# Moving small operations of a two-block MLP kernel between pairs and engines

## The edit

Six things change.

- In a pair that ends with transpose batches, down units stand between and behind the batches, and fewer behind the up products.
- The layer norm's statistics are taken row tile by row tile in the first pair of the next group, and its moments, scales and normed tiles are made in the second pair; before, all statistics stood at the end of the second pair and the normed tiles at the end of the third.
- GpSimd makes five of the seven low parts of each group's input, VectorE the first two.
- The last part of the token mixing of batch 1 (twelve three-matmul products) runs between the seven up products of pair 0, and the transposes of the first group stand ahead of it.
- The transposes of the next group move to other pairs (the table BATCHES_AT), and GpSimd's sums of inputs to earlier ones (T_AT).
- VectorE's low part of the down weights comes one step later in a pair, and some SBUF buffers change places.

```diff
 KB = 3
-PAD = 640
+PAD = 16
 AHEAD = 3
...
 PRODUCTS = ((B11, A11), (T2_, 3 + S2), (B21, A12), (T3_, 3 + S3), (T1_, 3 + S1), (T4_, A22), (B22, 3 + S4))
-DOWNS_AFTER = (2, 2, 2, 2, 1, 1, 2)
+DOWNS_AFTER = {0: (2, 2, 2, 2, 1, 1, 2), 2: (2, 2, 1, 1, 1, 1, 1, 1, 2), 3: (2, 1, 1, 1, 1, 1, 1, 1, 1, 2)}
 UNITS = [(t, f) for t in range(NT) for f in range(2)]
 BATCHES = ((0, 0), (0, 1), (1, 0), (1, 1), (2, 1), (3, 1), (2, 0), (3, 0))
-BATCHES_AT = ((2, 2, 2, 2, 0, 0), (0, 0, 2, 3, 3, 0), (0, 0, 2, 2, 2, 2, 0, 0), (0,) * 8)
-T_AT = (4, 5, 6)
+BATCHES_AT = ((0, 2, 2, 2, 2, 0), (0, 0, 3, 3, 2, 0), (0, 0, 2, 2, 2, 2, 0, 0), (0,) * 8)
+T_AT = (4, 4, 5)
+DVE_IN = 2
 LATE_IN = 4
...
             den = sb(a, "den", [P, 2, GT, 2])
+            x_split = sb(a, "x_split", [P, B, 2, NT, DM], F32R)
             tok_stage = sb(a, "tok_stage", [P, S])
             tok_w = sb(a, "tok_w", [P, 2, TOK_CH, S], F32R)
-            x_split = sb(a, "x_split", [P, B, 2, NT, DM], F32R)
             h_tok = sb(a, "h_tok", [P, 2, 2, DM], F32R)
...
             u3 = sb(b_, "u3", [P, HN])
+            up_odd = sb(b_, "up_odd", [P, 2, 7, 2 * P], F32R)
+            raw_down = sb(b_, "raw_down", [P, 2, 2, DM])
+            c_raw = sb(b_, "c_raw", [P, 3, HN])
             hidden = sb(b_, "hidden", [P, 2, 2, 2, S], F32R)
             pad = sb(b_, "pad", [P, PAD])
-            up_odd = sb(b_, "up_odd", [P, 2, 7, 2 * P], F32R)
-            raw_down = sb(b_, "raw_down", [P, 2, 2, DM])
             down_w = sb(b_, "down_w", [P, 2, 2, 2, DM], F32R)
             to_turn = sb(b_, "to_turn", [P, NT, DM])
-            c_raw = sb(b_, "c_raw", [P, 3, HN])
 
...
         in_low = sem("in_low")
+        in_low_pool = sem("in_low_pool")
         up_done = sem("up_done")
...
 
+                tt = nc.gpsimd.tensor_tensor
                 if g:
-                    pool.wait_ge(in_low, 7 * g)
-                tt = nc.gpsimd.tensor_tensor
+                    pool.wait_ge(in_low, DVE_IN * g)
                 pool.wait_ge(in_copied, 8 * g + 4)
...
                 pool.wait_ge(t_made, 4 * g + 2)
+                if g == 0:
+                    low_input(0, 2)
                 tt(t_in[:, 2], blk(1, 1), blk(0, 1), ALU.subtract).then_inc(t_made, 1)
                 pool.wait_ge(t_made, 4 * g + 3)
+                if g == 0:
+                    low_input(0, 3)
+                    low_input(0, 4)
                 pool.wait_ge(in_copied, 8 * g + 8)
...
                 pool.wait_ge(t_made, 4 * g + 4)
+
+            def low_input(g, i):
+                pool.wait_ge(in_high, 7 * g + i + 1)
+                src = t_in[:, T_OF[i]] if i in T_OF else raw_block(i)
+                nc.gpsimd.tensor_tensor(in_t[:, i, 1], src, in_t[:, i, 0].bitcast(F32), ALU.subtract
+                                        ).then_inc(in_low_pool, 1)
+                pool.wait_ge(in_low_pool, (7 - DVE_IN) * g + i - DVE_IN + 1)
 
...
             sum_inputs(0)
+            low_input(0, 5)
+            low_input(0, 6)
             for q in range(1, NQ):
                 g, j = group_of(q)
+                if j == 0:
+                    for i in range(LATE_IN, 7):
+                        low_input(g, i)
                 if q + 1 < NQ:
...
                     sum_inputs(g + 1)
+                if g + 1 < NGROUP and j == PAIRS_OF[g] - 1:
+                    for i in range(DVE_IN, LATE_IN):
+                        low_input(g + 1, i)
 
...
                 mix_hidden(1, 1, t, score_bank[0])
+            first_batch(2)
+            first_batch(3)
             pe.wait_ge(x_low_end, 2)
...
                     mix_hidden(1, m, t, score_bank[1 - m])
-            first_batch(2)
-            first_batch(3)
-            for t in range(NT):
-                if t == 0:
-                    pe.wait_ge(x_done, 2 * NPAIR)
-                    pe.wait_ge(h_low, 4)
-                if t >= 2:
-                    pe.wait_ge(u_done, NT + t - 1)
-                for m in range(2):
-                    mix_out(t, m, o_bank[t % 2])
-                if t < 4:
-                    first_batch(4 + t)
-
+                first_batch(4 + 2 * m)
+                first_batch(5 + 2 * m)
             def up(q, i):
...
                 use[0] += 1
-                if j == 0:
-                    pe.wait_ge(in_low, 7 * g + i + 1)
+                if j == 0 and i < DVE_IN:
+                    pe.wait_ge(in_low, DVE_IN * g + i + 1)
+                if j == 0 and i >= DVE_IN:
+                    pe.wait_ge(in_low_pool, (7 - DVE_IN) * g + i - DVE_IN + 1)
                 for c in range(2):
...
 
+            def last_mix(t):
+                if t == 0:
+                    pe.wait_ge(x_done, 2 * NPAIR)
+                    pe.wait_ge(h_low, 4)
+                if t >= 2:
+                    pe.wait_ge(u_done, NT + t - 1)
+                for m in range(2):
+                    mix_out(t, m, o_bank[t % 2])
+
             def pair(q):
...
                 units = iter(UNITS)
+                after = DOWNS_AFTER[BATCHES_AT[g][j]]
                 for i in range(7):
...
                     up(q, i)
+                    if q == 0 and i < NT:
+                        last_mix(i)
                     if q:
-                        for _ in range(DOWNS_AFTER[i]):
+                        for _ in range(after[i]):
                             down(q - 1, *next(units))
                 for b in range(BATCHES_AT[g][j]):
-                    if g and turned % 8 == 0 and b == 0:
-                        pe.wait_ge(nat_ready, NT * g)
+                    if turned % 8 == 0 and b == 0:
+                        if g:
+                            pe.wait_ge(nat_ready, NT * g)
+                        else:
+                            pe.wait_ge(u_done, 2 * NT)
                     if b < 2:
...
                     turn_batch(turned + b)
+                    for _ in range(after[7 + b]):
+                        down(q - 1, *next(units))
 
...
                 if g and i == 0:
-                    act.wait_ge(in_low, 7 * g)
-                    act.wait_ge(t_made, 4 * g)
+                    act.wait_ge(in_low, DVE_IN * g)
+                    act.wait_ge(in_low_pool, (7 - DVE_IN) * g)
                 dst, src = raw_in[:, c, h * HN:(h + 1) * HN], batch_bank(k)[:, 0:HN]
...
                 high_hidden(q, 0, product_bank(q, 2)[:, 0:HN])
+                if g in (1, 2) and j == 1:
+                    act.wait_ge(ln_step, LN_STEPS * g)
+                    nc.scalar.activation(dev[:], var[:], ACT.Sqrt).then_inc(dev_done, 1)
                 if q and q + 1 < NQ:
...
                 high_hidden(q, 3, c_raw[:, 2])
-                if g in (1, 2) and j == 1:
-                    act.wait_ge(ln_step, LN_STEPS * g)
-                    nc.scalar.activation(dev[:], var[:], ACT.Sqrt).then_inc(dev_done, 1)
                 for b in range(BATCHES_AT[g][j]):
...
             high_x(2 * NPAIR - 1)
-            copy_batch(1)
+            for k in range(1, 4):
+                copy_batch(k)
+            high_input(0, 0)
             for m in range(2):
+                copy_batch(4 + 2 * m)
                 high_h(1, m, score_bank[1 - m])
-                copy_batch(2 + m)
-            high_input(0, 0)
-            for k in range(4, 8):
-                copy_batch(k)
-            for i in range(1, 7):
+                copy_batch(5 + 2 * m)
+                if m == 0:
+                    high_input(0, 1)
+            for i in range(2, 7):
                 high_input(0, i)
...
 
-            def norm_before(ln):
-
-                dve.wait_ge(mixed, NT * (ln + 1))
-                for j in range(NT):
-                    nc.vector.bn_stats(stats[:, j, :], natural[:, NT * ln + j, :]).then_inc(ln_step, 1)
+            def row_stats(ln, j):
+                dve.wait_ge(mixed, NT * ln + j + 1)
+                nc.vector.bn_stats(stats[:, j, :], natural[:, NT * ln + j, :]).then_inc(ln_step, 1)
+
+            def row_moments(ln):
                 for j in range(NT):
...
 
-            def norm_after(ln):
+            def row_scales(ln):
 
...
                     dve.wait_ge(in_turned, 8 * (ln + 2))
-                for j in range(NT):
-                    nc.vector.tensor_scalar(to_turn[:, j, :], natural[:, NT * ln + j, :],
-                                            moments[:, j, 0:1], r[:, 3, j:j + 1],
-                                            ALU.subtract, ALU.mult).then_inc(nat_ready, 1)
+
+            def normed(ln, j):
+                nc.vector.tensor_scalar(to_turn[:, j, :], natural[:, NT * ln + j, :],
+                                        moments[:, j, 0:1], rstd[:, 3, j:j + 1],
+                                        ALU.subtract, ALU.mult).then_inc(nat_ready, 1)
 
...
                 opening = g > 0 and j == 0
+                normed_group = g in (1, 2)
+                scaling = normed_group and j == 1
+                if q == 0:
+                    add_mixed(1, 0, o_bank[0])
                 dve.wait_ge(up_done, 7 * q + 2)
...
```

(55 more changed lines are left out.)

## The computation

```python
# attention over a window of 15 keys to each side and 24 block summaries, then two MLP blocks
x = attention(q, k, v)                       # B=2, S=768, H*D=512
xt = x.transpose(0, 2, 1)
h = np.maximum(xt @ w_tok1, 0.0) @ w_tok2    # token mixing, 768 -> 256 -> 768
u = x + h.transpose(0, 2, 1)
x = u + np.maximum(u @ w_ch1, 0.0) @ w_ch2   # channels, 512 -> 1536 -> 512
mu = np.mean(x, axis=-1, keepdims=True)
var = np.mean((x - mu) ** 2, axis=-1, keepdims=True)
xn = (x - mu) / np.sqrt(var + 1e-06) * g_ln
return x + np.maximum(xn @ w2_ch1, 0.0) @ w2_ch2   # channels, 512 -> 2048 -> 512
```

## Where the time went without the edit

| | before |
|---|---|
| median of 3 runs | 664.21 us |
| profiled execution | 664.86 us, span 663.1 us |
| TensorE matmuls busy | 598.0 us (90%) |
| VectorE busy | 359.4 us (54%) |
| ScalarE busy | 244.9 us (37%) |
| GpSimd busy | 247.2 us (37%) |
| granted TensorE clock, mean | 0.964 |
| chain that ended last: PE / DVE / ACT / issue | 65% / 18% / 8% / 5% |

### One profiled run, no edit

How to read it: one execution, slowest core, us unless ns; L and a number is a source line. 1 busy time by engine, 2 the same in 40 slices (tenths; PEclk the granted TensorE clock), 3 DMA queues, 4 the chain that set the end, 5 groups by cost and what they waited for, 6 DMA issues and landing times.

```text
span 663.1 us, 8253 instructions
## 1 busy us (share of the span) xinstructions
PE 598.0 (90%) x2976; PEld 513.7 (77%) x2976; DVE 359.4 (54%) x695; ACT 244.9 (37%) x450; POOL 247.2 (37%) x247
## 2 busy tenths in 40 slices
PE   5999998878999899986998798699998999999997
PEld 2777887757888787875787687588887788898896
DVE  5568656283444558654442876523445784444435
ACT  3577655242332235332323532233332633333321
POOL 5464744170333663320334533332227433333300
PEclk9899999898999989988999799889998999999999
DMA  8887540001111011111101111101111111111302
GB/s 230 238 232 217 162 130 2 1 0 64 63 65 63 2 63 64 64 63 64 63 20 46 64 63 64 63 1 64 64 64 63 65 63 65 64 64 63 128 0 96
DMA packets 24896, 50.34 MB, mean 76 GB/s; under 512 B 7596, under 2 KB 7832, under 8 KB 24856
## 3 DMA queue, kind: packets, MB, share of 16 engines
q1 hardware_dynamic: 24304, 49.37, 22.6%
q10 hardware_dynamic: 552, 0.44, 0.3%
HBM read 46.07 MB, written 3.15 MB: 74 GB/s over the span
## 4 chain that ended last, share of the span: by engine, by line
PE 65%; DVE 18%; ACT 8%; issue 5%; POOL 1%; DMA 1%; SPq 0%; DVEq 0%; ACTq 0%; POOLq 0%
PE bank L478 63%; DVE down_w L880 5%; DVE hidden L955 3%; ACT hidden L796 3%; DVE in_t L880 3%; ACT down_w L792 2%; DVE c_raw L1022 2%; DVE c_raw L1028 1%; PE bank L571 1%; DVE c_raw L1036 1%; DVE neg_scores L898 1%; DVE to_turn L993 1%; DMA k_sb<-k_w 1%; ACT probs L723 1%; PE bank L513 1%
## 5 line engine op out<-in xcount | busy, mean ns | idle before, releaser
L478 PE MATMUL bank<-down_w,hidden 128*128 128x512 f32 x1008 | 272.2, 403 | 3.4 <-DVE hidden L955 3.3
L478 PEld LDWEIGHTS bank<-down_w,hidden 128*128 128x128 f32 x1008 | 191.5, 193 | 34.5 <-issue 5.4
L478 PE MATMUL bank<-in_t,up_odd 128*128 128x384 f32 x588 | 124.5, 348 | 10.4 <-DVE c_raw L1022 4.3
L478 PE MATMUL bank<-in_t,up_even 128*128 128x384 f32 x588 | 122.1, 345 | 12.4 <-ACT p L802 5.5
L478 PEld LDWEIGHTS bank<-in_t,up_odd 128*128 128x128 f32 x588 | 108.8, 195 | 22.5 <-issue 9.6
L478 PEld LDWEIGHTS bank<-in_t,up_even 128*128 128x128 f32 x588 | 107.8, 194 | 23.1 <-ACT p L802 6.7
L796 ACT ACTIVATE hidden<-c_raw 128x384 fp32r<-128x384 f32 x84 | 44.2, 527 | 216.6 <-DVE c_raw L1022 118.2
L420 POOL TENSOR_TENSOR up_even<-sums_up,up_even 128x1024 fp32r<-128x1024 f32 x14 | 33.5, 2396 | 158.8 <-ACT up_even L786 158.7
L420 POOL TENSOR_TENSOR up_odd<-sums_up,up_odd 128x1024 fp32r<-128x1024 f32 x14 | 33.6, 2400 | 145.5 <-ACT up_odd L786 145.5
L955 DVE SCALAR_TENSOR_TENSOR hidden<-c_raw,hidden 128x384 fp32r<-128x384 f32 x84 | 59.0, 702 | 48.0 <-ACT hidden L796 48.0
L1003 DVE TENSOR_TENSOR u<-bank,p 128x384 f32<-128x384 f32 x28 | 15.6, 557 | 69.5 <-PE bank L478 68.0
(11 more groups left out here) (87 smaller groups left out, 724.2 us busy)
## 6 DMA issues: line engine op xcount, KB each, us to landing
raw_up<-w_ch SPq DMA_DIRECT2D x28, 512.0 KB, 4.3
raw_down<-w_ch SPq DMA_DIRECT2D x28, 512.0 KB, 3.5
k_sb<-k_w SPq DMA_DIRECT2D x16, 273.0 KB, 4.3
v_own<-v_w SPq DMA_DIRECT2D x8, 390.0 KB, 3.3
q_sb<-q_t SPq DMA_DIRECT2D x8, 384.0 KB, 5.4
v_turned<-v_t SPq DMA_DIRECT2D x8, 384.0 KB, 3.4
out<-natural SPq DMA_DIRECT2D x12, 256.0 KB, 3.1
tok_stage<-w_tok SPq DMA_DIRECT2D x4, 384.0 KB, 3.9
```

The source lines that it names most:

```text
L478: return nc.tensor.matmul(dst, lhs, rhs, start=start, stop=stop, skip_group_check=True)
```

## Timing with the edit

New time over old: 0.969, so faster.

The changed kernel takes 643.92 us (643.48 to 645.15) against 664.27 us (663.83 to 666.57) for the kernel before in the same session; the ratio is 0.969, with a 95% interval of 0.9663 to 0.9716. It is 20.4 us faster. 33 us had been forecast.

A forecast was written before the change was run, and what follows sets the result against it. TensorE was taken to bound the kernel, its matmuls busy 598.0 of 663.1 us, so gaps count. Terms summed 16 + 10 + 7 + 3 - 3 = 33 us, giving 631 us, 621 to 645 in 8 cases of 10.

The forecast's parts named there:

- Layer norm: TensorE's two waits for normed tiles, two for copy p and slow down matmuls behind them: of 20 us, 16 come back.
- Transposes: TensorE's waits for c_raw L1036, c_raw L1028 and raw_in at the transposes: down units cover them, 10 us back.
- Mixing inside pair 0: Output products of the mixing up to pair 1, 28.7 us before: GpSimd's sums and low parts become the limit, 7 us back.
- Group changes: Fewer low inputs on VectorE ahead of c_raw give 3 us.
- new waits: Opening pairs: GpSimd's low parts ahead of its weight sums hold up ScalarE; new waits cost some 3 us.
- the other side: Late GpSimd, slowed VectorE and c_raw delayed in scaling pairs: new waits over 33 us, time 668 us; chance of slower 0.03.

## Review

### Why the prediction was right in direction and too large

The time was forecast at 631 us, within 621 to 645, and came to 643.9 us: faster, as said, but by 20.4 us where 33 were summed. That it stayed inside the range, 1.1 us below the top, was in part luck: a line of the diff that the forecast overlooked gave 12.7 us or more, and a cost put at nothing net took 15.2.

- **The main cause of the gain** is that TensorE waits less for VectorE: VectorE's work moved away from the moments at which TensorE needs a join (VectorE's addition of PSUM products) or a normed tile, and down units cover some of the waits left. With the down units taken out from between the transposes and the 1.65 us low part of the down weights back ahead of the sixth product's join, the kernel took 666.75 us, so these two together are worth 22.8 us. Spreading the layer norm is worth 13.5 us: with it back at its old places the kernel took 657.4 us.
- **The main cause of the shortfall** is GpSimd's new work, the low parts of the inputs, at its place in the queue. With the low inputs of groups 1 to 3 back on VectorE the kernel took 628.7 us, 15.2 us less than the changed kernel. These three terms, with the 1 us by which pair 1 starts later, make 22.8 + 13.5 - 15.2 - 1.0 = 20.1 us, close to the 20.4 measured. But the effects overlap, and the balance leaves out the moved batches and input sums: pair 11 became 5.6 us shorter when the sums left it (3.9 of them remain when the cover and the order are both undone), while pair 10, which they entered, grew by 2.5. No run undoes those moves, so the close agreement proves nothing, and what they are worth stays open.
- **Layer norm: 16 us forecast.** Right, with 13.5 us measured. The waits for normed tiles are gone. The first scaling pair grew from 15.8 to 19.6 us, but with the low inputs back on VectorE it took 16.5, so most of that is not the layer norm's.
- **Transposes: 10 us forecast, from covering them with down units.** Right for a kernel without the other line that repairs the same waits: with the low part of the down weights at its old place the cover is worth 10.1 us (666.75 against 656.64). The prediction passed over the line that moves that low part behind the sixth product's join. With it in place the cover adds only 1.7 us, within the noise; the line itself is worth 12.7 us with the cover and 21.1 without, partly in pairs that have no transposes.
- **Mixing inside pair 0: 7 us forecast.** Wrong in sign: pair 1 starts 1.0 us later than before, and with the mixing ahead of pair 0, and the rest of the change kept, the kernel took 637.5 us, 6.4 us less. The prediction named GpSimd's chain of sums and low parts as the limit there, rightly, but overlooked what hangs on it. ScalarE's copy p of the first product, which the third product needs, stood in its queue behind all seven high inputs, the sixth of which waited 5.0 us for one of GpSimd's sums, and TensorE waited 6.0 us for it. With that copy ahead of the last two high inputs the kernel took 637.6 us.
- **Group changes: 3 us gained and 3 us of new waits forecast.** This term was mis-sized most: taking the low parts back from GpSimd gained 15.2 us, where the sum had them cost nothing. The mechanism named, GpSimd's low parts ahead of its weight sums holding up ScalarE, was the right one. With only those two swapped in GpSimd's queue the kernel took 627.6 us, 16.3 us less. Its price was set too low because a GpSimd operation does not merely come late: while it runs, a VectorE subtraction that reads both inputs from SBUF is held up (2.50 us instead of 0.56), and behind the resulting gap TensorE is slow too (six down matmuls in 2.90 us instead of 1.54).
- **A term that was missing:** GpSimd's sums of the next group's inputs now fall on the end of pairs with transposes. With three of the four moved into an idle stretch of the same pair the kernel took 630.9 us, 13.0 us less. But the kernel before paid for its sums too: the five pairs that hold them in one kernel or the other take 94.9 us before and 95.7 after, so a good part of the 13.0 us was there already. The prediction had "VectorE slows beside it" only in its sentence on the other side.

Four repairs together (low inputs back on VectorE, input sums earlier, the copy p earlier, and the first low input of pair 0 earlier) gave 605.97 us, a further 38 us; with the offload to GpSimd kept and its weight sums put first instead, 608.1 us. So with good orders the offload is neither a gain nor a loss that these runs can show; its place in the queue was the loss.

### What to carry to other kernels

Before moving work to GpSimd, look at what VectorE does in the microseconds in which it will run: here the same GpSimd operations cost 13 to 16 us more or less by their place alone. In a queue that is worked off in order, put what others wait for ahead of what is merely large, and check every queue for a small operation behind one that waits for a slow engine. When summing up a change, price each moved line of the diff, the one-line moves too, and ask which lines repair the same wait: one such line was worth 12.7 us here, and it left 1.7 of the 10.1 us that the rearranged down units give without it.

### What the runs showed of the hardware

**VectorE beside GpSimd.** How long an operation takes VectorE beside GpSimd depends on where its inputs lie. With both in SBUF it can last as long as GpSimd's operation; the joins, which read one from PSUM, took 0.53 to 0.56 us every time in the changed kernel. The layer norm's scale chain shows how little the size matters. This is the version with the earlier input sums, in its pair 7:

```profile
269.72 0.17 DVE L1022 TENSOR_TENSOR rstd<-rstd 128x6 f32<-128x6 f32 x1
269.84 2.40 POOL L422 TENSOR_TENSOR up_even<-sums_up,up_even 128x1024 fp32r<-128x1024 f32 x1 [9.36 <-ACT up_even L824]
269.92 2.34 DVE L1024 TENSOR_TENSOR rstd<-rstd,var 128x6 f32<-128x6 f32 x1
```

An operation on six elements per partition takes 0.17 us, and the next of the same size 2.34 us, because GpSimd's operation began 0.08 us ahead of it. By contrast the row statistics, which read one input from SBUF, took 0.68 us beside GpSimd and without it. It holds the other way too: an input sum of 128x768 on GpSimd took 1.83 us alone and 2.67 when it started under VectorE's 2.40 us subtraction.

**The clock behind a gap.** Waits of about 3 us in TensorE's queue were followed by matmuls at or near the lower of the two clock levels (1.2 and 2.4 GHz): the changed kernel's busy times in three stretches, the second with the 3.06 us wait in it, the third just behind that wait (bounds and length, then busy us and instructions of TensorE's matmuls and loads, VectorE, ScalarE and GpSimd, then the granted clock, DMA share and GB/s), are

```profile
205.00:222.40 17.40, 17.40 (x91) 15.53 (x90) 8.50 (x12) 5.91 (x10) 7.80 (x5) 1.00 0.18 62
222.40:236.00 13.60, 10.54 (x48) 8.96 (x47) 6.20 (x6) 2.68 (x6) 8.04 (x7) 0.87 0.22 77
226.60:230.00 3.40, 3.32 (x11) 2.80 (x12) 0.58 (x2) 1.37 (x3) 1.76 (x1) 0.56 0.45 168
```

The mean granted clock fell from 1.00 to 0.87, and to 0.56 in the 3.4 us behind the wait, where six down matmuls took 2.71 us instead of 1.54. So the repair of a 3.06 us wait in pair 4 shortened the pair by 4.6 us (20.9 to 16.3). The Trainium skill, page "TensorE: Matmul & The Clock Gate", section "Part 1: The HAM clock gate (the "warmup" mystery)", has the two levels and puts the change down to the array's recent activity; the trace agrees in that the clock was 1.00 in the 17.4 us of unbroken matmuls and 0.56 behind the wait.
